# Layer 1's tokens 768 to 2303 through a seven-product block scheme

### Which function is being tuned?

```python
# B, H, S, D = 4, 8, 576, 64: four batches of 576 tokens, 2304 tokens in all
attn = softmax(mask(q @ k.T / sqrt(D)))      # half of the heads local (32), half strided (32)
x = (attn @ v) -> [2304, 512]
xn = x / sqrt(mean(x*x) + 1e-6) * rms_g
h = silu(xn @ w_gate) * (xn @ w_val)         # layer 1: 512 -> 1536
x = h @ w_out                                # 1536 -> 512
h2 = relu(x @ w_in) ** 2                     # layer 2: 512 -> 2048
out = h2 @ w_out2                            # 2048 -> 512
```

### Which lines change?

Layer 1's chunks are kept for tokens 0 to 767 only, as 512 and 256 in turn for each of the 12 parts. Tokens 768 to 2303 go through the seven-product scheme in two rounds of six steps, ahead of layer 2's three rounds of eight. A step of layer 1 has two sets of seven products, the gate's and the value's, on 256 hidden units; DVE and ACT make the gated hidden tiles from the combined blocks. SP loads sets and out pieces in turns. ACT's copy of the first product stands ahead of the copy that waits for POOL's sums. The opening has 35 attention steps, and 13 go beside the chunks. POOL's subtractions are cut into pieces of at most 256 columns; DVE's operand work is cut in two. The loops of the engines' programs are written out.

```diff
-PROLOGUE = GROUPS + R_READY
+PROLOGUE = 3 * GROUPS - 1
+WIDTH = (BLK, PAIR - BLK)
+CHUNKS1 = 2 * PARTS1
+ROUNDS = ((1, 1), (1, 2), (2, 0), (2, 1), (2, 2))
+STEPS_OF = tuple(PARTS1 // 2 if layer == 1 else PARTS2 for layer, _ in ROUNDS)
+OPERAND_CHUNK = {12: (B11,), 14: (B21, B22), 16: (T1,), 18: (T3,), 20: (T2,), 22: (T4,)}
+TOKEN_CHUNK = {14: T1, 16: T3, 18: T2, 20: T4}
+NARROW = 256
...
@@ SP @@
+            for n in range(STEPS1 - 1):
+                for c in range(C2):
+                    load_set(2 * n + 3 + c)
+                    load_out(n + 1, c)
...
@@ POOL @@
+            def low_parts(lo, raw, hi):
+                for first in range(0, lo.shape[1], NARROW):
+                    cols = slice(first, min(first + NARROW, lo.shape[1]))
+                    op = nc.gpsimd.tensor_tensor(lo[:, cols], raw[:, cols], hi[:, cols].bitcast(F32), ALU.subtract)
+                return op
...
+            for n in range(STEPS1):
+                low_in(2 * n + 2)
+                low_out(n, 0)
+                if n + 1 < STEPS1:
+                    low_in(2 * n + 3)
+                low_out(n, 1)
...
@@ PE @@
+            def begin_set(m, r):
...
+                elif m:
+                    pe.wait_ge((hidden, gated_done)[m % 2], 4 * ((m - 1) // 2) + 2)
+                multiply(a, m, A11, r, B11, True, False)
...
+                if m:
+                    pe.wait_ge(combined, COMBINED * m)
...
+                multiply(b, m, S2, r, T2, True, True)
+                multiply(c, m, S3, r, T3, True, True)
+            def end_set(m, r):
...
+                multiply(d, m, S1, r, T1, True, False)
+                pe.wait_ge(p1_copied, m + 1)
+                multiply(a, m, A12, r, B21, False, True)
+                pe.wait_ge(combined, COMBINED * m + U2)
...
+                multiply(b, m, A22, r, T4, True, True)
+                pe.wait_ge(combined, COMBINED * m + C22)
+                multiply(d, m, S4, r, B22, False, True)
...
+            begin_set(0, 0)
+            down(CHUNKS1 - 1, range(KC), LATE_BANKS)
+            end_set(0, 0)
+            begin_set(1, 0)
+            end_set(1, 0)
+            for n in range(1, STEPS1):
+                r = ROUND_OF[n]
                 for j in range(2):
+                    begin_set(2 * n + j, r)
+                    end_set(2 * n + j, r)
+                for j in range(2):
+                    down2(n - 1, j)
...
@@ ACT @@
+            def gated_step(n):
+                m = 2 * n
+                copy_first(m)
...
+                for tile, which in ((3, C22), (0, None), (1, C21), (2, C12)):
...
+                    nc.scalar.activation(hid2[:, tile, :], gate, ACT.Tanh, scale=0.5).then_inc(tanh_done, 1)
+                copy_first(m + 1)
+                high_in(m + 2)
+                high_sums(m + 2)
+                next_operands(n, True)
+                high_out(n, 0)
+                next_operands(n, False)
+                for i, tile in enumerate(HIDDEN_ORDER[1]):
+                    act.wait_ge(hidden, 4 * n + i + 1)
+                    nc.scalar.activation(h2_hi[:, n % 2, tile, :], hid2[:, tile, :], ACT.Copy).then_inc(h2_hi_done, 1)
+                if n + 1 < STEPS1:
+                    high_in(m + 3)
+                    high_sums(m + 3)
+                high_out(n, 1)
...
@@ DVE @@
+            def gated_step(n):
...
+                combine(m, U2, u2_sb[:, :], b, p1_sb[:, :])
+                combine(m, U3, u3_sb[:, :], c, u2_sb[:, :])
+                combine(m, C22, gated[:, 3, :], d, u3_sb[:, :])
+                double_silu2(n, 0)
+                double_silu2(n, 1)
+                combine(m, C21, gated[:, 1, :], b, u3_sb[:, :])
+                combine(m, C12, gated[:, 2, :], d, u2_sb[:, :])
+                double_silu2(n, 2)
+                double_silu2(n, 3)
...
+                m = 2 * n + 1
...
+                combine(m, C22, hid2[:, 3, :], d, u3_sb[:, :])
+                times_value(n, 0)
...
+                combine(m, C21, hid2[:, 1, :], b, u3_sb[:, :])
+                times_value(n, 1)
+                combine(m, C12, hid2[:, 2, :], d, u2_sb[:, :])
+                times_value(n, 2)
+                times_value(n, 3)
```

More of the change, by code:

```diff
@@ L69 @@
 PIECES2 = 4
[L70 to L75, removed]
 TB = 384
 PAIR = 2 * TB
-PAIRS = T // PAIR
-assert PAIRS * PAIR == T and C2 == 2 and KC == 4
-STEPS2 = PAIRS * PARTS2
+WIDTH = (BLK, PAIR - BLK)
+CHUNKS1 = 2 * PARTS1
+TILES1 = KC * CHUNKS1
+assert PAIR * (T // PAIR) == T and C2 == 2 and KC == 4 and S < PAIR < 2 * S
+XCOLS = (S, PAIR - S)
+ROUNDS = ((1, 1), (1, 2), (2, 0), (2, 1), (2, 2))
+STEPS_OF = tuple(PARTS1 // 2 if layer == 1 else PARTS2 for layer, _ in ROUNDS)
+FIRST_STEP = tuple(sum(STEPS_OF[:r]) for r in range(len(ROUNDS) + 1))
+STEPS1, STEPS = FIRST_STEP[2], FIRST_STEP[-1]
+ROUND_OF = tuple(r for r, steps in enumerate(STEPS_OF) for _ in range(steps))
+SETS1 = 2 * STEPS1
+SETS = SETS1 + STEPS - STEPS1
+FIRST_SET = tuple(2 * n if n <= STEPS1 else SETS1 + n - STEPS1 for n in FIRST_STEP)
 TILES2 = 2 * KC
@@ L275, in build, with chunk_tokens, beside @@
         HALVES = ((0, 2), (2, 4))
[L277 to L290, removed]
+        def chunk_tokens(c):
+            return bass.ds((c % 2) * BLK, WIDTH[c % 2])
+        def beside(c):
+            batch, s = divmod(PROLOGUE + c, GROUPS)
+            return batch, s, batch >= B
@@ L291, in operand, with ends_load @@
+        def ends_load(c):
+            return c % 2 == 1
+        def operand(r, e):
+            m = PAIR * ROUNDS[r][1]
             k, t = {B11: (0, 0), T1: (0, 0), B21: (2, 0), T4: (2, 0), T3: (0, TB), B22: (2, TB), T2: (2, TB)}[e]
             return acc[:, k:k + 2, m + t:m + t + TB]
[L294 to L305, removed]
+        def weight(w, m, a, k):
+            plain = {A11: k, A12: 2 + k, A22: 4 + k} if m < SETS1 else {A11: k, A12: 2 + 2 * k, A22: 3 + 2 * k}
+            first = P * {**plain, S1: 6 + k, S2: 8 + k, S3: 10 + k, S4: 12 + k}[a]
+            return w[:, m % 2, first:first + P]
@@ new lines, in raw_blocks @@
+        def raw_blocks(m):
+            raw0, raw1 = raw_w[:, 0, :], raw_w[:, 1, :]
+            if m < SETS1:
+                a11, a12, a21, a22 = (raw[:, h * 2 * P:(h + 1) * 2 * P].rearrange("p (k f) -> p k f", k=2)
+                                      for raw in (raw0, raw1) for h in range(2))
+                return a11, a12, a21, a22
+            raw0, raw1 = (raw.rearrange("p (k c f) -> p k c f", k=2, c=2) for raw in (raw0, raw1))
+            return raw0[:, :, 0, :], raw1[:, :, 0, :], raw0[:, :, 1, :], raw1[:, :, 1, :]
@@ L352, in _, with load_set, load_out @@
             sp.dma_start(v_sb[:, 1, :], v_local[1]).then_inc(v_in[1], 16)
-            load_part1(0, 0, first=True)
+            load_part1(0, first=True)
             load_units(0, GPU)
             load_units(0, 2 * GPU)
-            load_part1(1, 1)
+            load_part1(1)
             load_units(0, 3 * GPU)
             load_units(1, 0)
-            load_part1(2, 2)
-            for t in range(GROUPS + GPU, PROLOGUE, GPU):
+            load_part1(2)
+            for t in range(GROUPS + GPU, PROLOGUE + 1):
                 load_units(*divmod(t, GROUPS))
[L362 to L367, removed]
+            for part in range(PARTS1):
+                for c in (2 * part + 1, 2 * part + 2):
+                    batch, s, drain = beside(c)
                     if not drain:
                         load_units(batch, s)
[L370 to L383, removed]
+                if part + 3 < PARTS1:
+                    load_part1(part + 3)
+            def load_set(m):
+                for i in range(2):
+                    sp.wait_ge(w_split[i], PARTS1 + m)
+                    piece = weights1[2 * (m // 2 % (PARTS1 // 2)) + i, m % 2] if m < SETS1 else weights2[(m - SETS1) % PARTS2, i]
+                    sp.dma_start(raw_w[:, i, :], piece).then_inc(w_in[i], 16)
+            def load_out(n, c):
+                if c == 0 or n:
+                    sp.wait_ge(w_split[2 + c], n + (PARTS1 if c == 0 else 0))
+                piece = weights1[2 * (n % (PARTS1 // 2)) + c, 2] if n < STEPS1 else weights2[(n - STEPS1) % PARTS2, 2 + c]
+                sp.dma_start(raw_w[:, 2 + c, :], piece).then_inc(w_in[2 + c], 16)
             def store(tokens, tiles, added):
@@ L387, in store @@
                 sp.dma_start(out[:, tiles, tokens], acc[:, tiles, tokens]).then_inc(stored, 16)
[L389 to L397, removed]
+            load_set(0)
+            load_set(1)
+            for c in range(C2):
+                load_out(0, c)
+            load_set(2)
+            for n in range(STEPS1 - 1):
+                for c in range(C2):
+                    load_set(2 * n + 3 + c)
+                    load_out(n + 1, c)
+            for n in range(STEPS1, STEPS):
+                if n + 1 < STEPS:
+                    load_set(gate_set(n + 1))
+                for c in range(C2):
+                    load_out(n, c)
+                r = ROUND_OF[n]
```

(219 more changed lines are left out.)

520 lines of the change are left out of this document (221 added, 299 removed).

### What does the profiler show before the change?

How to read it: one execution, slowest core, us unless ns; L and a number is a source line. 1 busy time by engine, 2 the same in 40 slices (tenths; PEclk the granted TensorE clock), 3 DMA queues, 4 the chain that set the end, 5 groups by cost and what they waited for, 6 DMA issues and landing times.

```text
span 952.6 us, 15241 instructions
## 1 busy us (share of the span) xinstructions
PE 937.4 (98%) x5224; PEld 851.0 (89%) x5224; DVE 631.1 (66%) x1155; ACT 469.8 (49%) x898; POOL 493.9 (52%) x402
## 2 busy tenths in 40 slices
PE   7999999999999999999999998999999999999998
PEld 5888888887888888888888898999999999999998
DVE  6876667857668655776865557775677665655555
ACT  4763345434444433533322337565766657565642
POOL 2444334635545455453332256867576766666551
PEclk9999999999999999999999999999999999999999
DMA  7622332243332222232122222213123212232211
GB/s 209 203 90 62 112 125 78 81 132 96 111 105 82 98 99 97 70 106 60 55 59 63 66 68 66 80 53 88 49 84 122 77 65 69 67 133 66 66 45 66
DMA packets 44656, 83.96 MB, mean 88 GB/s; under 512 B 5056, under 2 KB 6976, under 8 KB 44608
## 3 DMA queue, kind: packets, MB, share of 16 engines
q1 hardware_dynamic: 44176, 82.95, 27.9%
q10 hardware_dynamic: 432, 0.43, 0.1%
HBM read 78.64 MB, written 4.72 MB: 88 GB/s over the span
## 4 chain that ended last, share of the span: by engine, by line
PE 92%; DVE 2%; DMA 2%; ACT 1%; POOL 1%; issue 1%; SPq 1%; ACTq 0%; POOLq 0%; DVEq 0%
PE bank L628 81%; PE bank L543 3%; PE bank L567 3%; PE bank L555 1%; DMA raw_w<-weights 1%; PE bank L540 1%; PE bank L578 1%; DMA k_sb<-kT 1%; POOL w_lo L410 1%; PE bank L597 0%; PE bank L590 0%; DVE acc L1129 0%; ACT hid L1012 0%; ACT w_hi L863 0%; DVE x_lo L1061 0%
## 5 line engine op out<-in xcount | busy, mean ns | idle before, releaser
L410 POOL TENSOR_TENSOR w_lo<-raw_w,w_hi 128x512 fp32r<-128x512 f32 x168 | 217.1, 1313 | 299.3 <-ACT w_hi L863 299.3
L628 PE MATMUL bank<-x_hi,w_hi 128*128 128x384 f32 (+3 forms) x816 | 292.8, 359 | 0.6 <-ACT p_sb L991 0.6
L628 PE MATMUL bank<-x_hi,w_lo 128*128 128x384 f32 (+3 forms) x816 | 289.2, 354 | 0.0
L628 PE MATMUL bank<-x_lo,w_hi 128*128 128x384 f32 (+3 forms) x816 | 289.0, 354 | 0.0
L628 PEld LDWEIGHTS bank<-x_hi,w_lo 128*128 128x128 f32 x816 | 153.6, 188 | 15.7
L628 PEld LDWEIGHTS bank<-x_hi,w_hi 128*128 128x128 f32 x816 | 153.7, 188 | 15.1 <-ACT p_sb L991 0.9
L628 PEld LDWEIGHTS bank<-x_lo,w_hi 128*128 128x128 f32 x816 | 153.8, 188 | 13.7
L1129 DVE TENSOR_TENSOR acc<-bank,acc 128x512 f32<-128x512 f32 (+1 forms) x220 | 130.9, 630 | 52.7 <-PE bank L628 52.6
L628 PE MATMUL bank<-w_hi,w2o_hi 128*128 128x384 f32 x384 | 129.0, 336 | 1.9 <-DVE acc L1225 1.9
L410 POOL TENSOR_TENSOR w2o_lo<-raw_w,w2o_hi 128x512 fp32r<-128x512 f32 x48 | 68.7, 1452 | 118.4 <-ACT w2o_hi L863 118.4
L628 PE MATMUL bank<-w_hi,w2o_lo 128*128 128x384 f32 x384 | 129.0, 336 | 0.0
(11 more groups left out here) (78 smaller groups left out, 1381.8 us busy)
## 6 DMA issues: line engine op xcount, KB each, us to landing
raw_w<-weights SPq DMA_DIRECT2D x240, 256.0 KB, 2.8
q_sb<-qT SPq DMA_DIRECT2D x15, 288.0 KB, 3.3
k_sb<-kT SPq DMA_DIRECT2D x30, 144.0 KB, 4.2
v_sb<-v_local SPq DMA_DIRECT2D x8, 390.0 KB, 4.9
out<-acc SPq DMA_DIRECT2D x2, 1536.0 KB, 6.8
v_sb<-v_strided SPq DMA_DIRECT2D x8, 325.0 KB, 4.3
out<-acc SPq DMA_DIRECT2D x4, 384.0 KB, 2.4
mask_sb<-consts_bf ACTq DMA_DIRECT2D x1, 224.0 KB, 3.3
```

What stands on the lines that cost most here:

```text
L410: nc.gpsimd.tensor_tensor(lo, raw_w[:, i, :], hi.bitcast(F32), ALU.subtract).then_inc(w_split[i], 1)
L628: mm = nc.tensor.matmul(ps[:, 0:width], w[:, col:col + P], x, start=(first and p == 0), stop=(last and p == 2), skip_group_check=True)
```

### How fast was the old version?

| | |
|---|---|
| time, median of 3 runs | 954.19 us (952.62 to 955.49) |
| the profiled execution: time, span | 954.39 us, 952.6 us |
| PE busy | 937.4 us (98%), 5224 matmuls |
| DVE, ACT, POOL busy | 631.1 us (66%), 469.8 us (49%), 493.9 us (52%) |
| chain that ended last, PE's share | 92%, with L628 (the layers' products) at 81% |

### What happened to the run time?

The edit cost 1.8% of the run time.

| | before | after |
|---|---|---|
| time, median of 4 runs | 953.7 us (952.62 to 955.49) | 969.87 us (969.45 to 971.25) |
| ratio, 95% interval | | 1.0179 (1.0164 to 1.0193) |
| profiled execution: time, span | 954.39, 952.6 us | 969.91, 968.1 us |

The account below looks back on a forecast made before the run. TensorE was taken to bound the kernel: records times pitch, plus waits. From 953.7 us, about 7 us gained on products and 4 us on attention, against 3 to 4 us lost on chunks, gave 946 us, range 932 to 959.

Parts of the forecast that it names:

- the order of the seven products leaves just enough time: Between the gate's set and the value's set no output product hides the combining, yet the product order was claimed to suffice.
- 3 to 4 us of waiting on the chunks: Layer 1's chunks of 256 leave less time for VectorE's sums between two banks, with operand work added: 3 to 4 us lost.
- POOL rise to about 80% busy: GpSimd, 67% busy in the 384-wide steps before the change, was to rise to about 80%.
- Strongest way to the other side: Twelve gated steps: POOL or DVE falls behind, 1.5 us each, 18 us, giving 964 us; slower had chance 0.15.
- only about 7 us: Layer 1's matrix products: 432 us before, 425.5 us after, a gain of only about 7 us.
- The 132 ns: Time of a 256-wide product, taken from the stretch alternating 512 and 256 wide at 175 ns each.
- another 4 us gained: Twelve attention steps move from beside the chunks (2.66 us each) into the opening (2.3 us each): about 4 us gained.
- the forecast's balance of about nothing: Attention moved into the opening gains about 4 us; narrow chunks lose 3 to 4 us against it.

### Why was the prediction wrong?

The forecast was 946 us, range 932 to 959; the kernel takes 969.87 us, 16 us more than the kernel before.

A gated step, in what follows, is a step of layer 1 in the new scheme: seven products for the gate and seven for the value on 256 hidden units, then the output products of the step before, 132 matrix products in all. There are twelve, numbered 0 to 11.

**What failed: that in a gated step "the order of the seven products leaves just enough time".** The forecast put 3 to 4 us of waiting on the chunks and nothing on the gated steps. For the products, the combining and the silu alone that holds: in the two steps (4 and 10) without operands to split nothing is lost, 22.88 us being 132 products at 173.3 ns. The forecast left out that the next round's token operands (B11 ... T4) are split into high and low parts inside the same steps. It counted DVE's operand work only for the chunks, not for the gated steps, where in an ordinary step (2, 3, 6 to 9) DVE subtracts one operand between the gate's set and U2, the first sum of the value's set.

**The main cause.** In ten of the twelve gated steps PE waits, nearly always for DVE, and they take 27.2 us in all over what their products need. In an ordinary step, DVE's subtraction `x_lo` (an operand's low part) stands ahead of U2 and waits 2.3 us for ACT's `x_hi` (its high part), which stands behind ACT's copies of the next weight set; PE stands 1.2 us at the product whose bank U2 has to read first, for shorter times at later products of the step, and the step takes 24.7 us for 22.9. With the token operands left out of the gated steps alone, the kernel took 948.35 us, 21.5 us less. With ACT's `x_hi` moved ahead of the weight copies and nothing else, it took 955.37 us, and the ordinary steps fell to 22.9 us; with DVE's `x_lo` moved behind the first value tile instead, 957.73 us. In the six ordinary steps, which lose 11.3 us, the order is shown to be the cause: moving ACT's copy gave back 11.2 us of it, and a POOL with far less to do only 3.8.

**The second part: POOL slows DVE.** DVE's operation value times gate takes 1021 ns with both inputs in SBUF beside POOL, 540 ns when one input is in PSUM. With POOL's subtractions cut to a quarter in the gated steps the first figure fell to 714 ns and the kernel took 955.97 us. The Trainium skill's page "SBUF — State Buffer", section "Who interferes with whom", says that a VectorE instruction with two SBUF inputs contends with GpSimd's reads and one with at most one SBUF input, outside the two-port modes, does not. The trace agrees in which forms slow: only those with two SBUF inputs, and another of them took 0.93 us with POOL running and 0.56 us in a pause of POOL's. The forecast had POOL rise to about 80% busy; it was at 87 to 89%. The parts of the two causes overlap, since a shorter `x_lo` also shortens the wait for U2; the 14.5 us from moving ACT's copy and the 13.9 us from the lighter POOL don't add up. In steps 5 and 11, which split T2 and T4, the two reorderings move nothing (they kept 25.1 to 25.2 and 24.8 us); the lighter POOL took them from 25.9 to 23.1 and from 24.8 to 23.9 us. There PE waits for output banks that DVE reads late, and less work beside DVE helps; whether another order would do as well was not run.

**The start of the scheme, a term that the forecast did not have.** With the operands left out, the first two gated steps together still took 5.6 us more than their products need. PE stood 3.1 us for ACT's copy of a first product, which stood behind copies waiting 2.3 us for POOL's sums, and went at half pace for about 3 us after it. The kernel before lost time too where its seven-product steps begin, with layer 2; the window from 560 to 650 us, of each engine the busy time and the number of records, PE first:

```profile
560.00:650.00 90.00, 87.56 (x500) 85.99 (x499) 61.86 (x105) 55.24 (x105) 64.77 (x53) 0.98 0.21 63
```

At 173.3 ns, 90 us hold 519 products and not 500. That loss of some 3 us is gone in the changed kernel (331 products in the 57 us from 583 us), so only about half of the 5.6 us is new.

**"Strongest way to the other side: POOL or DVE falls behind in the twelve gated steps, 1.5 us each, 964 us."** The place was right, and it is DVE that PE waits for. The size was 27.2 / 12 = 2.3 us a step. The mechanism was right in part: POOL does slow DVE, but in the ordinary steps DVE does not fall behind for want of speed, it stands idle 2.3 us for ACT. That order was there to be read in the programs, and it should have made this the likely case.

**The gain from the products, "only about 7 us".** Right as far as the paces show: 36 chunks of 36 products at 217 ns (281 us) gave way to 12 x 132 products, and these do go at 173.3 ns where nothing waits (274.5 us). Without the operand work the whole kernel took 0.994 (0.992 to 0.996) of the time of before, about 5 us less; that holds the other terms too, so it bears the 7 us out but does not measure them. The reason given was right too: 384-wide products cost 173 ns, 0.45 ns a column against 0.42 at 512, and this eats most of the eighth that the scheme saves. The 132 ns that the forecast gave a 256-wide product is too high (in a run they start 0.12 us apart in both traces), but its sum went by the pair's measured time and is not touched.

**Attention, "another 4 us gained", and the chunks, "3 to 4 us" lost.** The opening ended 30.8 us later (first tanh of layer 1 at 95.0 us against 64.2) where 27.6 were forecast, so a step there cost 2.57 us and not 2.3. The narrow chunks make PE wait 7.5 us for DVE's sums between the two output banks, about twice what was put there. Against that, the stretch beside the chunks gave back more: from the first tanh to the copy of the first of the seven products it took 505.9 us before, 431 of them products, and 193.1 us after, 150 of them products. What is left, attention and waits, fell from 75 to 43 us. So 32 us came back for the 30.8 us that the opening grew: together about 1 us gained, close to the forecast's balance of about nothing, with both sizes off.

### What carries over to other kernels?

When work for the next stage is put into a step, find for every engine which operation stands behind it in program order: in an engine that keeps its program's order an operation that waits holds all that follows, urgent or not. Here DVE's sum U2 needed nothing of ACT's and stood 2.3 us behind a subtraction that did, and moving one line of ACT's program was worth 14.5 us. Compare steps of one trace that differ in what is tucked into them: two steps of twelve without loss pointed to the operand work before any experiment. And price a scheme that saves products at the pitch of its own narrower products, not by their count.

### What did the runs show of the hardware?

In step 1 of the changed kernel, shortly after a PE gap of 2.3 us, ten products went at half pace:

```profile
324.60 0.44 PE L679 MATMUL bank<-x_hi,w_hi 128*128 128x384 f32 x1 [1.94 <-DVE u_sb L1245]
...
326.29 0.52 PE L679 MATMUL bank<-x_hi,w_hi 128*128 128x384 f32 x1
326.61 0.52 PE L679 MATMUL bank<-x_lo,w_hi 128*128 128x384 f32 x1
326.93 0.52 PE L679 MATMUL bank<-x_hi,w_lo 128*128 128x384 f32 x1
...
328.70 0.34 PE L679 MATMUL bank<-w_hi,w2o_lo 128*128 128x384 f32 x1
328.88 0.34 PE L679 MATMUL bank<-w_hi,w2o_hi 128*128 128x384 f32 x1
```

They start every 0.32 us, against 0.17 afterwards, and the window from 320 to 330 us has a mean granted clock of 0.83: TensorE ran at its lower level, 1.2 GHz, for about 3.3 us. PE had waited several times in the 25 us before (from one start to the next 1.4, 1.3, 1.5, 1.8, 0.9 and 2.3 us). That adds about 1.5 us to this step's loss (ten products at 0.15 us more each), so the waits of a stretch can cost more than their own length. In the run without token operands it came after one gap of 3.4 us: from 312.06 us on products started every 0.32 us for about 3 us, and the window from 306 to 316 us has a mean granted clock of 0.83. In the ordinary steps, with one gap of 1.4 us each, the clock stayed at 1.00.

Also unexpected: one operation on DVE takes 540 ns with its second input in PSUM and 1021 ns with it in SBUF beside a POOL that is busy for 87 to 89% of the time, and 714 ns where POOL had less to do. So work given to POOL is not free for DVE, and its price falls on the operations with two inputs in SBUF: in the gated stretch of the changed kernel their means lie between 605 and 1021 ns.
